# One head's rows in one piece in SBUF, queries rotated ahead of keys, the third weight tile split in the last pair, and a new order of work in attention

### Which function is being tuned?

```python
def rotate(x):
    x1, x2 = (x[..., :half], x[..., half:])
    return np.concatenate([x1 * cos - x2 * sin, x1 * sin + x2 * cos], axis=-1)
q_rot, k_rot = (rotate(q), rotate(k))
scores = scale * np.matmul(q_rot, k_rot.transpose(0, 1, 3, 2))
attn = np.exp(scores - np.max(scores, axis=-1, keepdims=True))
attn = attn / (np.sum(attn, axis=-1, keepdims=True) + 1e-09)
x = np.matmul(attn, v)                      # -> (2304, 512)
h = x @ w_in;  r = np.maximum(h, 0.0);  x = (s * (r * r) + b) @ w_out      # d_ff 2048
h = x @ w2_in; return (h * (1.0 / (1.0 + np.exp(-1.702 * h)))) @ w2_out
```

### What does the change do?

Raw and rotated rows of one head are held together, the 4 main tiles of q and then those of k, instead of q and k side by side in each tile, so one row of a load is 4 x 64 values in one piece. The rotation multiplies whole heads by tables that hold cosine and sine twice, made by ACT at the start. In the first pair q and k are loaded and rotated one after the other, each with its own semaphore, and PE waits for the one that it transposes. The third weight tile is split by ACT and DVE within the last pair. All orders and slots are new; `prep` runs three pairs ahead instead of two.

```diff
-    PE_ORDER = order("XQ@-1 XT@-1 prep0@2 IT@-1 X10@-1 X11@-1 X12@-1 X13@-1 S00@1 PV0@-1 H@-1 S01@1 prep1@2 S02@1 "
-                     "S03@1 S10@1 X00@0 X01@0 S11@1 ST@1 X02@0 X03@0 S12@1 S13@1 PV1@-1")
-    ACT_ORDER = order("exp10@0 hi01@-1 exp11@0 hi02@-1 expT@0 hi03@-1 exp12@0 exp13@0 xhi@-8 gate@-2 evac1@-2 hiQ@-1 "
-                      "hiT@-1 qk0@2 icp@-1 hi10@-1 hi11@-1 hi12@-1 hi13@-1 exp00@1 evac0@-1 qk1@2 exp01@1 exp02@1 "
-                      "exp03@1 hi00@0")
-    DVE_ORDER = order("gate@-2 sum1@-2 loQ@-1 loT@-1 klo0@2 lo10@-1 lo11@-1 lo12@-1 lo13@-1 max00@1 sum0@-1 max01@1 "
-                      "max02@1 max03@1 klo1@2 max10@1 lo00@0 max11@1 lo01@0 maxT@1 lo02@0 max12@1 max13@1 lo03@0 inv@0")
-    POOL_ORDER = order("eps@-1 finish@-3 rot0@2 rot1@2 xlo@-9 V1@-1 vlo1@-1 V0@0 vlo0@0")
-    SP_ORDER = order("put@-2 kcopy0@1 loadv1@-1 kcopy1@1 loadv0@0 load0@3 get@-2 qcopy0@2 load1@3 qcopy1@2")
-    SLOTS = [0, 1, 2, 1, 7, 6, 0, 1, 1, 2, 0, 3, 1, 2, 0, 3, 2, 3, 2, 0, 1, 3, 1, 2]
-    BANK_ORDER = (2, 3, 7, 6, 0, 1, 4, 5)
-    PE_FIRST = order("prep0@0 prep1@0 S00@0 S01@0 S02@0 S03@0 prep0@1 ST@0 S10@0 X00@0 X01@0 prep1@1 X02@0 XQ@0 X03@0 "
-                     "S11@0 S12@0 S13@0 prep0@2 S00@1 S01@1 S02@1 S03@1 prep1@2 S10@1 S11@1 S12@1 XT@0 S13@1 ST@1 "
-                     "prep0@3 X10@0 X11@0 X12@0 X13@0 X00@1 S00@2 S01@2 PV0@0 prep1@3 ST@2 S02@2 S03@2 S10@2 S11@2 "
-                     "S12@2 X01@1 X02@1 X03@1 X10@1 S13@2 PV1@0 XQ@1 XT@1 IT@0 X11@1 X12@1 X13@1 prep0@4 PV0@1 S00@3 "
-                     "S01@3 S02@3 S03@3 S10@3 X00@2 prep1@4 IT@1 X01@2 S11@3 ST@3 X02@2 X03@2")
...
+    PE_ORDER = order("XT@-1 X10@-1 X11@-1 IT@-1 X12@-1 X13@-1 S00@1 PV0@-1 H@-1 S01@1 S02@1 S03@1 ST@1 S10@1 S11@1 "
+                     "S12@1 X00@0 X01@0 S13@1 PV1@-1 prep0@3 X02@0 prep1@3 X03@0 XQ@0")
+    ACT_ORDER = order("exp12@0 hi01@-1 exp13@0 gate@-2 evac1@-2 qk0@2 hi02@-1 qk1@2 hi03@-1 hiQ@-1 hiT@-1 icp@-1 "
+                      "hi10@-1 hi11@-1 hi12@-1 hi13@-1 xhi@-8 split@-1 evac0@-1 exp00@1 exp01@1 exp02@1 exp03@1 expT@1 "
+                      "exp10@1 exp11@1 hi00@0")
+    DVE_ORDER = order("max10@1 max11@1 max12@1 max13@1 lo00@0 lo01@0 split@-1 gate@-1 sum1@-1 inv@0 klo0@3 lo02@0 "
+                      "klo1@3 lo03@0 loQ@0 loT@0 lo10@0 lo11@0 lo12@0 lo13@0 max00@2 sum0@0 max01@2 max02@2 max03@2 "
+                      "maxT@2")
+    POOL_ORDER = order("rot1@3 eps@0 V0@0 V1@0 vlo0@0 vlo1@0 finish@-1 xlo@-9 rot0@4")
+    SP_ORDER = order("qcopy1@2 kcopy0@2 loadv1@0 load0@4 loadv0@1 kcopy1@2 qcopy0@3 load1@4 put@0 get@0")
+    SLOTS = [1, 0, 5, 7, 1, 4, 3, 1, 2, 0, 1, 3, 0, 2, 1, 7, 6, 0, 2, 1, 7, 2, 1, 6]
+    BANK_ORDER = (6, 0, 7, 1, 2, 3, 4, 5)
+    PE_FIRST = order("prep0@0 prep1@0 S00@0 S01@0 S02@0 prep0@1 S03@0 ST@0 S10@0 prep1@1 X00@0 S11@0 S12@0 S13@0 S00@1 "
+                     "prep0@2 S01@1 S02@1 S03@1 S10@1 prep1@2 S11@1 ST@1 XQ@0 XT@0 X01@0 X02@0 S12@1 S13@1 X03@0 IT@0 "
+                     "X10@0 X11@0 X12@0 X13@0 prep0@3 PV0@0 S00@2 S01@2 S02@2 S03@2 ST@2 prep1@3 S10@2 S11@2 S12@2 "
+                     "S13@2 PV1@0 X00@1 X01@1 XT@1 XQ@1 X02@1 X03@1 prep0@4 prep1@4 X10@1 X11@1 X12@1 X13@1 PV0@1 "
+                     "S00@3 IT@1 S01@3 S02@3 ST@3 S03@3 S10@3 S11@3 X00@2 X01@2 S12@3 S13@3 PV1@1 prep0@5 X02@2")
...
-        first_in = [sem(f"first_in{i}") for i in range(3)]
+        first_in = [sem(f"first_in{i}") for i in range(4)]
+        first_tails_in = sem("first_tails_in")
+        tabs_twice = sem("tabs_twice")
...
-            raw = sb("raw", [P, TILES, 2, D])
-            byc = sb("byc", [P, NT, 2, D])
-            bys = sb("bys", [P, NT, 2, D])
+            raw = sb("raw", [P, TILES * 2 * D])
+            byc = sb("byc", [P, NT * 2 * D])
+            bys = sb("bys", [P, NT * 2 * D])
             rot = sb("rot", [P, TILES, 2, D])
             cos = sb("cos", [P, NT, HALF])
             sin = sb("sin", [P, NT, HALF])
+
+            cos_2 = sb("cos_2", [P, NT, 2, HALF])
+            sin_2 = sb("sin_2", [P, NT, 2, HALF])
...
-                halves = raw[:, first:end, :, :].rearrange("p t w (a f) -> p t (w a) f", a=2)
                 need(eng, done, count)
-                for tab, by in ((cos, by_cos), (sin, by_sin)):
-                    eng.tensor_tensor(by[:, 0:n, :, :].rearrange("p t w (a f) -> p t (w a) f", a=2), halves,
-                                      tab[:, 0:n, :].unsqueeze(2).broadcast_to([P, n, 4, HALF]), ALU.mult).then_inc(chain, 1)
+                for tab, by in ((cos_2, byc), (sin_2, bys)):
+                    eng.tensor_tensor(by[:, 0:2 * n * D].rearrange("p (w e) -> p w e", w=2),
+                                      raw[:, first * 2 * D:end * 2 * D].rearrange("p (w e) -> p w e", w=2),
+                                      tab[:, 0:n, :, :].rearrange("p t a f -> p (t a f)").unsqueeze(1).broadcast_to([P, 2, n * D]),
+                                      ALU.mult).then_inc(chain, 1)
                 eng.wait_ge(chain, 2 * count + 2)
                 if g >= 4:
 
                     eng.wait_ge(prep_t, 2 * (g // 2))
-                dst = rot[:, first:end, :, :]
-                eng.tensor_tensor(dst[:, :, :, 0:HALF], by_cos[:, 0:n, :, 0:HALF], by_sin[:, 0:n, :, HALF:D], ALU.subtract)
-                eng.tensor_tensor(dst[:, :, :, HALF:D], by_sin[:, 0:n, :, 0:HALF], by_cos[:, 0:n, :, HALF:D], ALU.add).then_inc(done, 1)
-
-            def first_products(eng, n, first, end, tab, chain):
-
-                tiles = slice(first, end)
-                halves = raw_0[:, tiles, :, :].rearrange("p t w (a f) -> p t (w a) f", a=2)
+                dst = rot[:, first:end, :, :].rearrange("p t w d -> p w t d")
+                c, s = group(byc, 0, n), group(bys, 0, n)
+                eng.tensor_tensor(dst[:, :, :, 0:HALF], c[:, :, :, 0:HALF], s[:, :, :, HALF:D], ALU.subtract)
+                eng.tensor_tensor(dst[:, :, :, HALF:D], s[:, :, :, 0:HALF], c[:, :, :, HALF:D], ALU.add).then_inc(done, 1)
...
+            def first_products(eng, w, first, end, tab, chain):
+
+                halves = group(raw_0, first, end)[:, w, :, :].rearrange("p t (a f) -> p t a f", a=2)
                 for table, by in ((cos, cos_0), (sin, sin_0)):
-                    eng.tensor_tensor(by[:, tiles, :, :].rearrange("p t w (a f) -> p t (w a) f", a=2), halves,
-                                      table[:, tab, :].unsqueeze(2).broadcast_to([P, end - first, 4, HALF]), ALU.mult).then_inc(chain, 1)
-
-            def first_sums(eng, n, first, end, chain, done):
-
-                tiles = slice(first, end)
-                eng.wait_ge(chain, 2 * n + 2)
-                both = [P, 2 * (end - first), 2, HALF]
-                c, s = (by[:, tiles, :, :].rearrange("p t w d -> p (t w) d") for by in (cos_0, sin_0))
-                dst = rot_0[:, tiles, :, :, :].rearrange("p t w u d -> p (t w) u d")
+                    eng.tensor_tensor(group(by, first, end)[:, w, :, :].rearrange("p t (a f) -> p t a f", a=2), halves,
+                                      table[:, tab, :].unsqueeze(2).broadcast_to([P, end - first, 2, HALF]), ALU.mult).then_inc(chain, 1)
+
+            def first_sums(eng, count, first, end, w, chain, done):
+
+                eng.wait_ge(chain, count)
+                n = (end - first) * (1 if w is not None else 2)
+                at = first * 2 + (n * w if w is not None else 0)
+                both = [P, n, 2, HALF]
...
+                    to = group(raw, *HEAD_TILES[h])
                     for w, t in enumerate((q_h, k_h)):
-                        sp.dma_start(raw[:, h * (NM + 1):h * (NM + 1) + NM, w, :], mains(t, 2 * p + h)).then_inc(qk_in[h], 16)
+                        sp.dma_start(to[:, w, 0:NM, :], mains(t, 2 * p + h)).then_inc(qk_in[h], 16)
                         if h == 0:
-                            dst, src = tails(raw, p, w, t)
-                            sp.dma_start(dst, src).then_inc(qk_in[h], 16)
+                            sp.dma_start(to[:, w, NM, :], tails(t, p)).then_inc(qk_in[h], 16)
...
-                pool.wait_ge(first_in[1], 32)
-                first_products(pool, 0, NM, NM + 1, slice(NM, NT), tails_step)
-                first_sums(pool, 0, NM, NM + 1, tails_step, first_tails)
-
-                pool.wait_ge(first_rotated, 2)
+                pool.wait_ge(first_tails_in, 32)
+                for w in range(2):
+                    first_products(pool, w, NM, NM + 1, slice(NM, NT), tails_step)
+                first_sums(pool, 4, NM, NM + 1, None, tails_step, first_tails)
+
+                pool.wait_ge(first_rotated, 4)
+                pool.wait_ge(tabs_twice, 2)
...
-                    pe.wait_ge(first_rotated, 1 + h)
                     r = ROW[0]
                     at = r + MAIN if h == 0 else r - P
                     for w, done in ((0, first_t), (1, prep_t)):
+                        pe.wait_ge(first_rotated, 2 * h + w + 1)
...
+                def split_third(p, _, __):
+
+                    if p == NPAIR - 1:
```

(81 more changed lines are left out.)

### What did one profiled run look like?

One profiled execution on the slowest core, in us unless ns is written; L12 is line 12 of the kernel. 1 busy time (PEld: TensorE's weight loads), 2 busy tenths in 40 slices (PEclk: granted clock), 3 DMA queues, 4 the chain that ended last, 5 costly groups with the idle time before them and its releaser, 6 DMA issues.

```text
span 1120.0 us, 16913 instructions
## 1 busy us (share of the span) xinstructions
PE 1088.4 (97%) x6522; PEld 1034.8 (92%) x6522; DVE 550.5 (49%) x877; ACT 500.8 (45%) x1029; POOL 248.1 (22%) x274
## 2 busy tenths in 40 slices
PE   5899999999999999999999999999999999999998
PEld 4799999998999999999999999999999999999997
DVE  6788888887766433333333346532332332333222
ACT  4778788888755322332333245422322322222222
POOL 6878788986720000000000000000000000000000
PEclk9999999999999999999999999999999999999999
DMA  4556555554234100000000014200000000000000
GB/s 114 123 137 142 137 146 148 139 121 105 80 111 132 39 1 1 1 1 1 1 1 1 1 57 131 77 1 1 29 1 29 1 11 18 1 29 1 29 1 29
DMA packets 83763, 59.47 MB, mean 53 GB/s; under 512 B 46548, under 2 KB 71396, under 8 KB 83684
## 3 DMA queue, kind: packets, MB, share of 16 engines
q1 hardware_dynamic: 82848, 57.90, 19.7%
q10 hardware_dynamic: 836, 0.49, 0.2%
HBM read 35.88 MB, written 4.79 MB: 36 GB/s over the span
## 4 chain that ended last, share of the span: by engine, by line
PE 84%; DVE 6%; ACT 3%; issue 3%; POOL 2%; DMA 1%; SPq 1%; ACTq 0%; DVEq 0%; POOLq 0%
PE psum L926 36%; PE psum L954 36%; PE psum L637 5%; PE psum L565 3%; PE psum L591 3%; DVE Xlo L788 2%; ACT E L695 1%; PE psum L580 1%; DVE QK L826 1%; DVE negmax L778 1%; DVE Xlo L792 1%; DVE XTlo L796 1%; ACT QK L758 1%; ACT Xhi L714 1%; ACT O L726 1%
## 5 line engine op out<-in xcount | busy, mean ns | idle before, releaser
L926 PE MATMUL psum<-xhi,Whi 128*128 128x384 f32 x768 | 257.7, 336 | 1.3 <-DVE Wlo L285 1.3
L926 PE MATMUL psum<-xhi,Wlo 128*128 128x384 f32 x768 | 257.8, 336 | 0.0
L926 PE MATMUL psum<-xlo,Whi 128*128 128x384 f32 x768 | 257.2, 335 | 0.0
L926 PEld LDWEIGHTS psum<-xhi,Whi 128*128 128x128 f32 x768 | 144.3, 188 | 5.8 <-DVE Wlo L285 1.6
L926 PEld LDWEIGHTS psum<-xlo,Whi 128*128 128x128 f32 x768 | 144.2, 188 | 4.1
L926 PEld LDWEIGHTS psum<-xhi,Wlo 128*128 128x128 f32 x768 | 144.1, 188 | 0.0
L907 DVE SCALAR_TENSOR_TENSOR glo<-act,sb_sb,ghi 128x384 fp32r<-128x384 f32 x96 | 59.5, 619 | 145.6 <-ACT ghi L894 145.6
L894 ACT ACTIVATE ghi<-act,sb_sb 128x384 fp32r<-128x384 f32 x96 | 59.2, 617 | 158.5 <-PE psum L954 150.3
L910 DVE TENSOR_TENSOR glo<-act,ghi 128x384 fp32r<-128x384 f32 x96 | 53.6, 559 | 152.6 <-ACT ghi L896 152.6
L954 PE MATMUL psum<-ghi,Whi 128*128 128x384 f32 x384 | 128.3, 334 | 0.0
L954 PE MATMUL psum<-glo,Whi 128*128 128x384 f32 x384 | 128.3, 334 | 0.0
(11 more groups left out here) (105 smaller groups left out, 1832.2 us busy)
## 6 DMA issues: line engine op xcount, KB each, us to landing
Q<-QK SPq DMA_DIRECT2D x60, 144.0 KB, 2.5
QK<-QK SPq DMA_DIRECT2D x30, 288.0 KB, 3.3
wraw<-in_moe_w_in_dram SPq DMA_DIRECT2D x32, 256.0 KB, 2.9
wraw<-in_moe_w_out_dram SPq DMA_DIRECT2D x32, 256.0 KB, 3.1
vraw<-in_v_dram SPq DMA_DIRECT2D x32, 128.0 KB, 2.9
raw<-in_q_dram SPq DMA_DIRECT2D x30, 128.0 KB, 2.6
raw<-in_k_dram SPq DMA_DIRECT2D x30, 128.0 KB, 2.8
inv_row<-inv_dram SPq DMA_DIRECT2D x16, 144.0 KB, 3.1
```

Of the source, the lines that this page charges most:

```text
L926: mm = pe.matmul(hps(n), w[i][:, kt * P:(kt + 1) * P], x[C % 2][:, kt, :], start=kt == 0 and j == 0, stop=kt == KT - 1 and j == 2)
```

### How fast was the old version?

| | us |
|---|---|
| time, median of 3 runs (range) | 1121.18 (1120.84 to 1121.55) |
| span of the profiled execution | 1120.0 |
| PE busy | 1088.4 (97%) |
| DVE busy | 550.5 (49%) |
| ACT busy | 500.8 (45%) |
| POOL busy | 248.1 (22%) |

### Faster or slower?

The edit hardly moved the run time (-0.22%).

| | before | after |
|---|---|---|
| time, median of 12 runs each, on one chip | 1120.91 us (1120.40 to 1121.79) | 1118.63 us (1117.67 to 1119.64) |
| span of the profiled execution | 1120.0 us | 1117.4 us |

The ratio is 0.9978, with a 95% interval of 0.9971 to 0.9985: 2.3 us faster, and clear of zero. The predicted step was 5.2 us.

A forecast was written before the change was run, and what follows sets the result against it. PE was taken to bound the kernel, with only its idle time ahead of about 336 us able to move. Terms 1 + 1.5 + 2 + 1 = 5.5 us off 1121.2 gave 1115.7, say 1116 us, range 1109 to 1122 us.

The forecast's parts named there:

- PE bounds the kernel: Whole kernel: PE is busy nearly all the time behind attention, so only its idle time ahead of about 336 us can move.
- Start: First 28 us, PE idle 13.45 us: longer pieces for the second head's load let POOL's steady rotations start earlier, 1 us gained.
- Second stretch: Second 28 us, PE idle 3.7 us: preparation further ahead and later `prep` jobs take POOL's slow rotations off PE's path, 1.5 us.
- Steady order: Nine attention stretches after the second, about 10.6 us idle: the new order of pairs regroups scores, maxima and exponentials, 2 us gained.
- The way named to the other side: Attention's 16 pairs: seven scores in a row outrun ACT and DVE, about 0.4 us longer bank wait each, ending about 1124 us.
- Third weight tile: First feed-forward matmuls (L926): splitting the tile early takes away about 1 us of a 1.3 us wait.
- The longer pieces of the loads: Second head's load at the start, 4.18 us long: pieces four times as long, counted within the 1 us taken there.

### Why was the prediction right in direction and wrong in size?

The prediction gave 1116 us, 5.2 us less; measured were 1118.63 us, 2.3 us less. The main cause of the measured outcome is that two waits near the end of attention went, neither of them in the steady order. One is the wait for the third weight tile: with the tile split late again the changed kernel took 1120.04 us against 1121.27 before, and with the tile alone moved the old kernel took 1119.95, so it is worth 1.2 to 1.3 us. The other is the wait for POOL's addition to the fourteenth pair's sums: with only that addition moved ahead of the first weight tile's split the old kernel took 1119.78 us against 1120.96, 1.2 us less. What else the change did cancels out: all new orders together are worth 1.9 us (1121.94 us with the old orders on the new layout, 1120.04 with the new ones, tile late in both), so 0.7 us beyond that addition, and the new layout and start cost 0.7 us (1121.94 against 1121.27). That the addition's 1.2 us are part of the orders' 1.9 rests on the old kernel; taking them back out of the new orders was not tried.

Point by point:

- **PE bounds the kernel, and only its idle time ahead of the feed-forward layers can move: nearly right.** From the 37th matmul on the line of the first feed-forward step on, both kernels take 792.57 us. But idle time was too narrow a measure: PE's idle time fell by 4.6 us and its busy time for the same matmuls rose by 2.0 us.
- **Start, 1 us gained: wrong, and of the other sign.** The step that failed put the second head's load and DVE's work behind it on the path to the end. In the trace before, PE waits for the tail tile on POOL, and the change gives that tile two more instructions, as the prediction had seen and not priced: from POOL's first product to its last sum 2.9 to 3.1 us instead of 2.2. With the old orders on the new layout the kernel took 1121.94 us against 1121.27. With the tile's products joined to two again, the changed kernel took 1117.59 us, 3.7 us less than the old one beside it.
- **Second stretch, 1.5 us: not found.** From PE's first transpose to the first score of the sixth pair the new orders take 87.2 us in two traces, with one more `prep` job done in that time; the old ones take 87.7 to 87.9 us in three traces and 87.1 in a fourth. In the changed kernel's own trace, in which the clock fell for a while (below), it is 87.9 us. A gain of half a microsecond is possible there, 1.5 us are not.
- **Steady order, 2 us: wrong sign.** The step took the score waits' idle time (1.2 us in a stretch of 28) as what a new order could give back. It did fall, from 4.7 to 3.2 us over eight pairs, but the transposes took more than that, and a pair is 0.1 us longer: 145.1 us instead of 144.3. The way named to the other side, each of the 16 pairs 0.4 us longer, did come true, with a quarter of its size, and not at the scores. Its 1124 us come out only if the 2 us of the new order are dropped as well: 1115.7 + 2 + 16 x 0.4 = 1124.1.
- **Third weight tile, 1 us: mechanism right, size short.** From the first to the 37th matmul on the line of the first feed-forward step it is 11.19 instead of 12.79 us, 1.6 us less; in the medians it is 1.1 to 1.3 us.
- **Missed: the last three pairs, 2.5 us.** The prediction averaged attention's stretches and never asked which of them were unlike. Of the nine stretches behind the second, the one from 252 to 280 us was the worst with 28.0 - 26.13 = 1.9 us of idle time against 1.2, and it held the wait for the inverse of the fourteenth pair's sums. With the addition moved, the old kernel has 1.5 of these 2.5 us; 0.3 us is the `prep` job that moved to the start, and the scores wait 1.2 instead of 2.1 us there.
- **The longer pieces of the loads: no effect on the time.** Packets under 512 B fell from 46548 to 13780, and the queue's share of the span only from 19.7% to 18.6%; the loads of q take 2.9 us from issue to landing after and 2.6 us before, and POOL's products 1.43 us as before. The Trainium skill, "DMA: Bandwidth & Descriptors", section "Why small descriptors are slow (HBM only)", gives a 256-byte descriptor 27% of overhead within the engine. The lower share of busy time agrees in direction. Loads of k did stand on the chain of waits in the trace before, and POOL waited 3.4 us for one of them ahead of 35.2 us; with the new layout and the old orders it waited 4.5 us for that load, and the kernel was not faster (1121.94 us against 1121.27).

What stays open: why the transposes are slower in the new steady order. A wait of 0.2 us in each pair for DVE's read of a bank is shown; the rest was not isolated. What the new orders do in the first five pairs lies within what one kernel's executions differ by there.

### What carries over to other kernels?

Before pricing a new order by the average idle time of a steady loop, list the places where the loop is not steady, and look there for a wait that stands in one pair only: here one addition of 0.2 us behind a weight split of 4.3 us cost 1.2 us, as much as new layout and new orders together gained without the early third tile (1120.04 us against 1121.27). Measure an order by the time between two fixed points of the work and not by idle time, since a matmul that starts late can be hidden under the record ahead of it and be shown as busy. An instruction on the path to the first matmul should not be cut in two without need: here that cost 0.6 to 0.9 us, as on POOL half the size took about the same time.

### What did the runs show of the hardware?

**The granted clock fell for about 3 us inside attention, in some runs only.** Windows of the changed kernel:

```profile
22.00:24.00 2.00, 1.61 (x13) 1.16 (x11) 1.80 (x4) 1.65 (x4) 2.00 (x2) 1.00 0.56 123
24.00:26.00 2.00, 1.00 (x5) 0.80 (x6) 1.62 (x3) 1.74 (x5) 1.92 (x3) 1.00 0.53 155
26.00:28.00 2.00, 1.89 (x8) 1.59 (x7) 1.23 (x3) 1.07 (x3) 1.86 (x3) 0.51 0.97 236
28.00:30.00 2.00, 1.79 (x10) 1.75 (x11) 1.11 (x2) 1.43 (x4) 1.92 (x3) 0.64 0.29 67
```

PE had been busy 1.00 of 2 us in the window ahead, against 1.75 in the same one before the change; then the grant was 0.51, its lower level of 1.2 GHz, and 8 matmuls made 1.89 us of busy time, where 13 had made 1.61 us at the full 2.4 GHz two windows earlier. In the next window the grant returned. The Trainium skill, "TensorE: Matmul & The Clock Gate", section "What's actually happening", states that the gate has two levels, half and full. The trace agrees: it shows 0.51 and 1.00, and 0.64 only as the mean of a window in which the grant changed. Three of the 12 runs of the changed kernel had a mean clock of 0.997 or 0.998, with a median of 1119.27 us, and the other nine 1118.40 us. All six runs at 0.998 or less are of kernels with the new orders (six of 28); of 75 runs with the old orders none was below 0.999. A run with the lower clock is thus about 0.9 us slower; from the first transpose to the sixth pair the trace above took 87.9 us, two of the same orders at a steady grant 87.2. What makes it fall is open: in those two traces PE was busy 0.90 and 0.81 us in one window of 2 us between 22 and 28 us, and the grant stayed at 1.00.

**On POOL a product of half a tile took about as long as one of the whole tile.** At the start, of the twelve products of 128x64 in three traces two took 0.32 us and ten 0.49 to 0.54 us; those of 128x128 took 0.45 to 0.64 us. From 128x512 to 128x640 the time does grow, 1.29 to 1.57 us.
